# Two of four value products of head A taken in three passes of high and low halves

### What does this kernel compute?

```python
scores = scale * np.matmul(q_rot, k_rot.transpose(0, 1, 3, 2))
scores = scores - np.max(scores, axis=-1, keepdims=True)
attn = np.exp(scores)
attn = attn / (np.sum(attn, axis=-1, keepdims=True) + 1e-09)
out = np.matmul(attn, v)
```

### Which lines change?

In tiles 1 and 3 of head A (tile 3 from pair 1 on, tile 1 from pair 2 on, both up to pair 14: 27 tiles) the exponential goes to PSUM (`o_ps[1]`), ACT copies it rounded to fp32r into `p_hi`, and DVE subtracts to get `p_lo`. POOL splits v of the two tiles likewise, once a pair. PE multiplies `v_hi` with `p_hi`, `v_lo` with `p_hi` and `v_hi` with `p_lo`. `take_o(n - 1, 1)` moves ahead of the exponential of tile 1, since that now writes `o_ps[1]`. On DVE `low_queries(n + 1, 1)` moves from step 1 to step 2 and `w_low` from step 2 (piece n-2) to step 6 (piece n-1).

```diff
+HALVED = (1, 3)
...
+        def halved(n, k):
+
+            return k in HALVED and (1 if k == HALVED[1] else 2) <= n < PAIRS - 1
+
+        def halves(n, k):
+
+            return 2 * n - 2 + HALVED.index(k)
...
+            def halve_v(m):
+
+                pool.wait_ge(v_loaded[m % 2], uses(m) * 32)
+                if m >= 2:
+                    pool.wait_ge(pv_done, PVS * (m - 1) + HALVED[1] + 1)
+                    pool.wait_ge(v_lo_done, m - 1)
+                v = V[m % 2][:, 0, 1 + HALVED[0]:2 + HALVED[1]:2, 0:D]
+                nc.gpsimd.tensor_copy(v_hi[:, :, 0:D], v).then_inc(v_hi_done, 1)
+                pool.wait_ge(v_hi_done, m)
+                nc.gpsimd.tensor_tensor(v_lo[:, :, 0:D], v, v_hi[:, :, 0:D].bitcast(F32), ALU.subtract).then_inc(v_lo_done, 1)
+                pool.wait_ge(v_lo_done, m)
...
+            nc.gpsimd.memset(v_hi[:, :, D:P].bitcast(F32), 1.0).then_inc(v_const, 1)
+            nc.gpsimd.memset(v_lo[:, :, D:P].bitcast(F32), 0.0).then_inc(v_const, 1)
...
             set_tails(2)
+            halve_v(1)
             for n in range(1, PAIRS):
...
                 if n >= 2:
                     divide(n - 2)
+                if halved(n + 1, HALVED[1]):
+                    halve_v(n + 1)
...
+                if s < BOTH and halved(n, s):
+                    act.wait_ge(o_taken, 2 * n)
+                    if s == HALVED[1] and halved(n, HALVED[0]):
+                        act.wait_ge(p_lo_done, halves(n, HALVED[0]))
+                        act.wait_ge(pv_done, PVS * n + HALVED[0] + 1)
+                    nc.scalar.activation(o_ps[1][:, :, 0:HALF], score_ps[:, :, 0:HALF], ACT.Exp, scale=SCALE)\
+                      .then_inc(exp_done, 1)
+                    act.wait_ge(exp_done, STEPS * n + s + 1)
+                    nc.scalar.activation(p_hi[:, :].rearrange("p (b c) -> p b c", b=2), o_ps[1][:, :, 0:HALF], ACT.Copy)\
+                      .then_inc(p_hi_done, 1)
+                    return
...
                 for s in range(STEPS):
+                    if s == 1 and n >= 2:
+                        take_o(n - 1, 1)
                     exp(n, s)
...
-                        if s == 1:
-                            take_o(n - 1, 1)
+                        if s == 1 and n == 1:
+                            take_o(0, 1)
...
+            def low_p(n, k):
+
+                dve.wait_ge(p_hi_done, halves(n, k))
+                nc.vector.tensor_tensor(p_lo[:, :].rearrange("p (b c) -> p b c", b=2), o_ps[1][:, :, 0:HALF],
+                                        p_hi[:, :].bitcast(F32).rearrange("p (b c) -> p b c", b=2), ALU.subtract)\
+                  .then_inc(p_lo_done, 1)
+
...
-                    if s == (2 if n == 1 else 1):
+                    if s == 2 and n == 1:
                         low_queries(n + 1, 1)
+                    if halved(n, s):
+                        low_p(n, s)
                     if s == 2 and n >= 2:
-                        w_low(n - 2)
+                        low_queries(n + 1, 1)
...
                     if s == 6:
                         invert(n - 1)
+                        w_low(n - 1)
...
-            w_low(PAIRS - 3)
...
+            def weigh_halves(n, k):
+
+                at = HALVED.index(k)
+                pe.wait_ge(v_lo_done, n)
+                pe.wait_ge(p_hi_done, halves(n, k))
+                for v, p in ((v_hi, p_hi), (v_lo, p_hi), (v_hi, p_lo)):
+                    if p is p_lo:
+                        pe.wait_ge(p_lo_done, halves(n, k))
+                    for half in range(2):
+                        ins = nc.tensor.matmul(o_ps[0][:, half, 0:HALF], v[:, at, :], p[:, half * HALF:(half + 1) * HALF],
+                                               start=False, stop=False)
+                ins.then_inc(pv_done, 1)
+
             def weigh(n, k, half):
+                if halved(n, k):
+                    if half == 1:
+                        weigh_halves(n, k)
+                    return
```

More of the change, by code:

```diff
@@ L86, in attention_then_mlp @@
         p_main = [sb(f"p_main{i}", [P, S]) for i in range(3)]
+        p_hi = sb("p_hi", [P, S], F32R)
+        p_lo = sb("p_lo", [P, S], F32R)
+        v_hi = sb("v_hi", [P, 2, P], F32R)
+        v_lo = sb("v_lo", [P, 2, P], F32R)
         oe = [sb(f"oe{c}", [P, 2, S]) for c in range(2)]
@@ L96, in attention_then_mlp @@
         o_ps = [ps[:, 4:6, :], ps[:, 6:8, :]]
+        p_hi_done = sem("p_hi_done")
+        p_lo_done = sem("p_lo_done")
+        v_hi_done = sem("v_hi_done")
+        v_lo_done = sem("v_lo_done")
         x_loaded = [sem(f"x_loaded{c}") for c in range(2)]
@@ L440, in _ @@
                 nc.gpsimd.memset(V[c][:, 1, :, 0:D], 1.0).then_inc(v_const, 1)
-            pool.wait_ge(v_const, 4)
+            nc.gpsimd.memset(v_hi[:, :, D:P].bitcast(F32), 1.0).then_inc(v_const, 1)
+            nc.gpsimd.memset(v_lo[:, :, D:P].bitcast(F32), 0.0).then_inc(v_const, 1)
+            pool.wait_ge(v_const, 6)
             nc.gpsimd.memset(expo[:, :], -0.5).then_inc(const_done, 1)
@@ L1015, in weigh @@
                         pe.wait_ge(v_loaded[c], uses(n) * 32)
-                        pe.wait_ge(v_const, 4)
+                        pe.wait_ge(v_const, 6)
                         pe.wait_ge(max_taken, STEPS)
```

### Where does the old version spend its time?

The page is one execution under the profiler, slowest core; times in us unless marked ns, Lnnn a source line. Parts: engine busy times, 40 slices in busy tenths (PEclk is TensorE's granted clock), DMA queues, the critical chain, the costliest instruction groups (busy, mean ns, idle before and its releaser), DMA issues.

```text
span 486.3 us, 7544 instructions
## 1 busy us (share of the span) xinstructions
PE 479.3 (99%) x2499; PEld 402.9 (83%) x2499; DVE 362.5 (75%) x566; ACT 255.3 (52%) x383; POOL 178.6 (37%) x208
## 2 busy tenths in 40 slices
PE   8899999999999999999999999999999999999997
PEld 8677888888888888888888878888888888888885
DVE  6767776787778678767866456999897899888731
ACT  4667777777677778777776353033223222322221
POOL 6855246426434642554361012343343121122110
PEclk9999999999999999999999999999999999999999
DMA  8503544545454544545423112233333233322232
GB/s 296 184 10 75 152 145 126 168 125 168 102 158 144 156 132 127 168 111 171 138 74 98 33 39 46 40 66 85 85 68 83 40 62 66 82 55 59 61 76 86
DMA packets 101006, 50.57 MB, mean 104 GB/s; under 512 B 90280, under 2 KB 90280, under 8 KB 99048
## 3 DMA queue, kind: packets, MB, share of 16 engines
q1 hardware_dynamic: 100152, 50.00, 38.1%
q10 hardware_dynamic: 816, 0.10, 0.1%
HBM read 33.33 MB, written 4.79 MB: 78 GB/s over the span
## 4 chain that ended last, share of the span: by engine, by line
PE 95%; DVE 2%; ACT 1%; DMA 1%; issue 0%; SPq 0%; DVEq 0%; ACTq 0%
PE ps L1022 25%; PE ps L1036 20%; PE ps L1050 20%; PE ps L989 18%; PE ps L960 8%; PE ps L1004 4%; DMA X<-x_in 1%; DVE X L681 1%; DVE nm L740 0%; ACT p_main L553 0%; DVE X L686 0%; ACT QK L509 0%; ACT QK L524 0%; DVE QK L715 0%; DVE KB L725 0%
## 5 line engine op out<-in xcount | busy, mean ns | idle before, releaser
L740 DVE TENSOR_REDUCE nm<-ps 128x1 fp32r<-128x576 f32 x144 | 108.0, 755 | 56.0 <-PE ps L960 54.0
L1022 PE MATMUL ps<-p_main,V 128*128 128x288 f32 x512 | 145.3, 406 | 0.0
L553 ACT ACTIVATE p_main<-ps 128x576 f32<-128x576 f32 x128 | 83.2, 650 | 47.0 <-PE ps L989 45.5
L1022 PEld LDWEIGHTS ps<-p_main,V 128*128 128x128 f32 x512 | 90.0, 190 | 13.7 <-ACT p_main L553 0.2
L381 POOL TENSOR_TENSOR X<-X,rope 128x1152 f32<-128x1152 f32 x26 | 68.3, 2643 | 89.2 <-DVE w_lo L757 89.0
L989 PE MATMUL ps<-QK 128*128 128x288 f32 x320 | 95.7, 380 | 0.8 <-ACT p_main L553 0.5
L1036 PE MATMUL ps<-w_hi,KB 128*128 128x512 f32 x288 | 91.5, 390 | 0.0
L1050 PE MATMUL ps<-w_hi,QK 128*128 128x512 f32 x288 | 91.0, 389 | 0.0
L989 PEld LDWEIGHTS ps<-QK 128*128 128x128 f32 x320 | 57.6, 189 | 20.8 <-issue 5.7
L989 PE MATMUL ps<-KB 128*128 128x288 f32 x320 | 67.8, 293 | 0.0
L574 ACT ACTIVATE X<-ps,neg_max 128x1024 f32<-128x1024 f32 x18 | 20.1, 1118 | 83.4 <-DVE neg_max L778 83.4
(11 more groups left out here) (88 smaller groups left out, 580.2 us busy)
## 6 DMA issues: line engine op xcount, KB each, us to landing
X<-x_in SPq DMA_DIRECT2D x13, 1152.0 KB, 5.1
V<-oe SPq DMA_DIRECT2D x213, 32.0 KB, 1.9
V<-v_in SPq DMA_DIRECT2D x32, 160.0 KB, 2.7
out<-X SPq DMA_DIRECT2D x18, 256.0 KB, 2.3
w_raw<-w_in SPq DMA_DIRECT2D x16, 256.0 KB, 2.9
xT<-x_in SPq DMA_DIRECT2D x2, 1152.0 KB, 10.3
xT<-oe SPq DMA_DIRECT2D x16, 144.0 KB, 2.4
inv<-inv_rows SPq DMA_DIRECT2D x16, 144.0 KB, 2.9
```

Of the source, the lines that this page charges most:

```text
L553: nc.scalar.activation(dst[:, :].rearrange("p (b c) -> p b c", b=2), score_ps[:, :, 0:HALF], ACT.Exp, scale=SCALE).then_inc(exp_done, 1)
L740: nc.vector.tensor_reduce(nm[g][:, at:at + 1], src[:, :, 0:HALF], AX_XY, ALU.max, negate=True)\
L1022: ins = nc.tensor.matmul(o_ps[a][:, half, 0:HALF], v, p[:, half * HALF:(half + 1) * HALF], start=(k == 0), stop=(k == 9))
```

### How long did it take before?

| what | value |
|---|---|
| time, median of 3 runs | 488.37 us (488.32 to 488.53) |
| the profiled execution's own time | 488.11 us |
| its span in the trace | 486.3 us |
| PE busy | 479.3 us, 99% |
| DVE busy | 362.5 us, 75% |
| ACT busy | 255.3 us, 52% |
| POOL busy | 178.6 us, 37% |
| granted PE clock | 1.0 throughout |
| chain that ended last | PE 95%, DVE 2%, ACT 1%, DMA 1% |

### What was expected?

The prediction took TensorE to bound the attention: 4.8 us saved over 27 tiles, less 1.5 to 4 us of waits for VectorE, leaves 1 to 3.5 us, so 485.6 us, range 483.4 to 489.0 us.

### Faster or slower?

Run time went up by 1.9%.

| | kernel before | changed kernel |
|---|---|---|
| time, median | 488.45 us (4 runs, 488.32 to 488.60) | 497.33 us (4 runs, 497.10 to 499.12) |
| ratio | | 1.0186, 95% interval 1.0169 to 1.0203 |
| span of the profiled execution | 486.3 us | 495.5 us |
| PE busy | 479.3 us, 99% | 482.3 us, 97% |
| DVE busy | 362.5 us, 75% | 385.4 us, 78% |

The changed kernel is slower by 8.9 us, outside the predicted range and on the other side. The whole of it grows in the attention: the first matmul of the second block starts at 273.55 us of the span before and at 282.76 us after, and 13 pairs (2 to 14) longer by 0.72 us make 9.4 us. The granted clock was 1.0 in both profiled executions.

What follows compares the result with a forecast made beforehand.

Steps and rivals of the forecast that it cites:

- The saving on TensorE: Product with v of a halved tile: three fp32r passes take 0.80 us against 0.97 us, saving about 0.18 us a tile.
- All of it on the path: TensorE in the attention: the 4.8 us saved over 27 tiles all shorten the path if the other engines keep up.
- The rotation 0.3 us later: GpSimd's rotation, released by low_queries: starts perhaps 0.3 us later because VectorE's first subtraction sits before the maximum of step 2.
- 0.4 us to spare: VectorE's maximum of step 6: started about 0.4 us ahead of being late for TensorE in the kernel before.
- TensorE to wait 0.1 to 0.3 us a pair there: TensorE behind VectorE's late addition and maxima: waits 1.5 to 4 us in all, leaving 1 to 3.5 of 4.8 us.
- the crowded stretch: VectorE's work around the addition and the maximum of step 6, which w_low joins; counted within TensorE's expected wait.
- ScalarE has time: ScalarE's two more copies a pair, each about 0.65 us, fit: exponential and copy take about 1.4 us after a tile's scores.
- just in time: VectorE's low part of a halved tile: needed only for the last two of six matmuls, so it should not be late.
- The way to the other side: Late addition and moved w_low cost TensorE 0.45 us a pair or more, 6.3 us against 4.8: 489.9 us; slower, chance 0.12.

### Why was the prediction wrong?

**The main cause** is the order of VectorE's work. In the changed kernel `low_queries`, which releases GpSimd's rotation, stands behind the subtraction of tile 1 and the maximum of step 2. With nothing changed but `low_queries` put back at step 1, the kernel took 489.07 us instead of 497.33: 8.3 of the 8.9 us. The rotation comes back late, VectorE's addition waits for it (0.90 us of idling instead of 0.44), and `w_low` now stands right behind that addition, so that VectorE's maxima come late and TensorE waits for them. With tile 1 back in float32 and everything else kept the kernel took 494.16 us, and with `low_queries` at step 1 on top of that 486.64 us.

The path had little to spare before. A pair has nine steps, 0 to 8, and TensorE may write the row scores of a step only when VectorE has taken the maxima of the step before. The maximum of step 6 ended at 150.47 us of the trace of the kernel before, 0.24 us ahead of the row scores of step 7 (the first line here is the row scores of step 2, the second those of step 7):

```profile
140.95 0.43 PE L960 MATMUL ps<-QK 128*128 128x288 f32 x2
...
150.71 0.43 PE L960 MATMUL ps<-QK 128*128 128x288 f32 x2
```

**The saving on TensorE: right.** I had said 0.18 us a tile. The three passes took 0.81 us against 0.97 us for the float32 product, and a kernel with one tile a pair in halves and no new wait had a pair of 16.66 us against 16.83 us.

**All of it on the path: wrong.** I had let 4.8 us count if the others kept up, and subtracted waits. But the loop through GpSimd and VectorE runs through TensorE only from step 7 to about step 1 of the next pair, and the products in halves run at steps 2 and 4, while the rotation is under way. In the changed kernel the loop sets the pair (17.55 us), and there the saved 0.36 us shortens a stretch that nothing waits for.

**The rotation 0.3 us later: right; 0.4 us to spare: wrong.** Between the row scores of step 2 and the rotation lay 2.14 us before (140.95 to 143.09) and 2.37 us after (145.21 to 147.58), 0.23 us more. TensorE arrived about 0.2 us earlier and not 0.36, since the last pass of tile 1 waited for its low part. Together these put the addition 0.45 us later against the row scores of step 6 (0.49 us ahead of them before, 0.04 us after). I had read about 0.4 us to spare; there were 0.24 us, and TensorE waited 0.27 us at step 7. The forecast's own figures give nearly that, 0.3 + 0.36 - 0.4 = 0.26 us, by luck: two errors of 0.16 us cancel.

**"TensorE to wait 0.1 to 0.3 us a pair there": the term that failed.** TensorE lost 1.07 us a pair, 13.9 us over 13 pairs, against some 4.8 us saved; the difference is 9.1 us, and 8.9 us were measured. The forecast priced one late maximum, that of step 6 (0.27 us); the largest part was missed, 0.49 us at the next pair's first row scores, behind the maximum of step 8. I had seen `w_low` join the crowded stretch but given it no price of its own. It also held up GpSimd: a small copy that took 0.23 us before took 0.69 us beside it, so that GpSimd's division started 1.96 us after the maximum of step 6 began, instead of 1.49 us. The division then fell on `low_keys`, which started 0.22 us after it instead of 0.76 us and took 1.81 us instead of 1.27. The kernel before had here:

```profile
151.21 1.42 POOL L409 TENSOR_TENSOR xT<-xT,inv 128x576 f32<-128x576 f32 x1
...
151.97 1.27 DVE L715 TENSOR_TENSOR QK<-X,QK 64x576 fp32r<-64x576 f32 x1
```

The kernel before with the two moves on VectorE alone, and no tile in halves, took 493.33 us, 4.8 us above itself without them.

The Trainium skill has a rule that fits this, on its page "SBUF — State Buffer", section "Who interferes with whom": "A DVE instruction with two SBUF inputs contends with a GpSimd instruction that reads SBUF", and the one that issues later blocks. By that rule `low_keys` would finish a fixed stretch after the division, and the traces agree: 0.61 us after it before (152.63 to 153.24) and 0.60 us after it in the changed kernel (157.62 to 158.22). Alone `low_keys` takes 0.75 us, so some 0.15 us of it did pass during the division. The traces agree on the other half of the rule too, that one SBUF input does not contend: `low_p`, whose other input is in PSUM, took 0.76 us at 148.51, in the midst of a rotation.

**ScalarE has time: right in the sum, wrong in the place.** Its two copies fit, but the copy of tile 1 comes behind `take_o` and the exponential. The low part that was to come just in time was 0.15 us late for TensorE in tile 1, and in time in tile 3. VectorE stood idle for 0.57 us in front of `low_p` (the subtraction) with the maximum and the release of the rotation behind it. With `low_queries` behind that wait the loop set the pair, 17.55 us; with it in front the pair took 16.87 us, and what was left, about 0.4 us, was the low part of tile 1, which now came later.

**The way to the other side** was named: a late addition and the moved `w_low` costing 0.45 us a pair or more, for 489.9 us. The mechanism is the one that came true, at 1.07 us a pair; the forecast gave slower a chance of 0.12 only.

**What stays open.** No run kept the late release in the changed kernel and took only `w_low` out of step 6, so how the 8.9 us divide between the two moves is not shown. With both undone, but `w_low` once more ahead of the rotation as in the kernel before, the halves still cost about 6 us (494.64 us): the late release does not need `w_low` behind the addition to be slow. With `low_queries` ahead even of the maximum of step 1 the changed kernel took 486.69 us, no faster than the one with tile 3 alone in halves (486.64 us): the 0.17 us a pair of tile 1 went into waits of 0.2 us for maxima on VectorE. An order that avoids those was not tried.

### What carries over to other kernels?

When an engine is busy without a gap, look for the slack of each loop that runs beside it, from a release through the slow helper and back, before pricing what is saved on the busy engine: here a path with 0.24 us to spare in a pair of 16.83 us turned 4.8 us saved on TensorE into a loss of 8.9 us. In an in-order program, put the operation that releases another engine's long work ahead of any operation that waits for a third engine. A reordering that comes with a change is a change of its own, and can be the larger one: in the runs here the place of a single 0.76 us operation was worth 7.5 and 8.3 us.

### What did the runs show that I had not expected?

- A VectorE operation with two SBUF inputs (`low_keys`) nearly came to a halt beside a GpSimd operation of 1.4 us: 1.81 us instead of 0.75 us when it started 0.22 us after it, 1.14 us when it started 0.89 us after (the changed kernel with `low_queries` at step 1). The reverse holds as well: the 0.29 us rounding copy of v on GpSimd took 0.82 us in the changed kernel when it started during `low_keys`.
- The six matmuls of three fp32r passes cost 0.81 us between starts, the two float32 ones (four records) 0.97 us, so a float32 matmul of this size costs 3.65 times an fp32r one (0.485 against 0.133 us), though the mean durations on the page of the kernel before, 0.41 and 0.29 to 0.38 us a record, differ far less.
- TensorE busy 97% and 99% tell the two kernels apart only faintly: 1.07 us of lost time a pair shows as a recorded wait of 0.34 us, since a matmul's row lasts about 0.29 us though the next may start 0.133 us after it: the first 0.15 us of each delay does not show as idle time (0.49 us shows as 0.34), and smaller gaps are not listed as waits. The distance between starts of the same operation showed all of it.
